# First up products of a chunk released by the gate's tanh, and one attention unit's weighing and transposes put at the last down step of the first network

## The edit

Two things are changed. At the first step of a chunk but the first, TensorE's first up product waits for the tanh of the gate of the step before, and for g_lo of the step before that, where it waited for g_lo of the step before. And the weighing, the transposes and the splitting of the transposed probabilities that stood in the slot of unit 14 (quanta 113, 115 and 116, under step 14) stand together at quantum 120, the first of step 15, ahead of its down products, on TensorE, ScalarE and VectorE alike. By the lags of the slots, these are the weighing of unit 12 and the transposes and the split of unit 13. The last chunk has no attention beside it and is left as it was in this.

```diff
@@ -74,6 +74,14 @@
     if c == NCH - 1:
         return []
     return [(off, n) for n in range(CHUNK_UNITS + W_LAG) for off in range(8) if slot_base(n) + off == q]
+
+
+def products_at(c, q):
+
+
+    late = (OFF_WEIGH, OFF_TRANSPOSE, OFF_PT)
+    moved = [(off, HOLE - 1) for off in late] if q == first_quantum(c, LAST_UP) and c < NCH - 1 else []
+    return [(off, n) for off, n in parts_at(c, q) if n != HOLE - 1 or off not in late] + moved
 
 
 
@@ -548,6 +556,8 @@
                         x_high((u - W_LAG) // GROUP)
                     if off == OFF_TRANSPOSE and n < CHUNK_UNITS:
                         normalise(u)
+                for off, n in products_at(c, q):
+                    u = CHUNK_UNITS * (c + 1) + n
                     if off == OFF_PT and 0 <= n - T_LAG < CHUNK_UNITS:
                         transposed_high(u - T_LAG)
 
@@ -854,7 +866,11 @@
                 if k == 0:
                     pe.wait_ge(w_ready, W_PARTS * (step + 1))
 
-                    wait_from(pe, g_ready, step if r == 0 else step - 1)
+                    if r == 0:
+                        wait_from(pe, squash_done, step)
+                        wait_from(pe, g_ready, step - 1)
+                    else:
+                        wait_from(pe, g_ready, step - 1)
                     if r == 0:
 
                         pe.wait_ge(x_ready, 2 * 8 * (c + 1) - 2)
@@ -915,7 +931,7 @@
                     last.then_inc(step_done, 1)
 
             def attention_at(c, q):
-                for off, n in parts_at(c, q):
+                for off, n in products_at(c, q):
                     u = CHUNK_UNITS * (c + 1) + n
                     if off == OFF_SCORE and n < CHUNK_UNITS:
                         score(u)
```

## The program it belongs to

```python
def _attn_ref(q, k, v, n_sink, window):          # q, k, v: 2 x 8 x 768 x 64
    scores = scale * np.matmul(q, k.transpose(0, 1, 3, 2))
    keep = is_sink | in_window                   # 4 sinks, window of 128
    scores = np.where(keep, scores, -1000000000.0)
    a = np.exp(scores - np.max(scores, axis=-1, keepdims=True))
    a = a / (np.sum(a, axis=-1, keepdims=True) + 1e-09)
    return np.matmul(a, v)

def _moe_ref(x, w_in, w_out):                    # 1536 x 512, hidden 2048
    h = x @ w_in
    g = h * (1.0 / (1.0 + np.exp(-1.702 * h)))
    return g @ w_out

def _moe2_ref(x, w_gate, w_val, w_out):          # hidden 1536
    gate = 1.0 / (1.0 + np.exp(-(x @ w_gate)))
    val = x @ w_val
    return gate * val @ w_out

# attention, heads joined to 1536 x 512, then the first network, then the second
```

## The kernel as it stood

| | before |
|---|---|
| time, median of three runs | 706.93 us (705.92 to 710.22) |
| span of the profiled execution | 704.6 us |
| TensorE matmul busy | 682.7 us (97%) |
| TensorE weight load busy | 561.9 us (80%) |
| ScalarE / GpSimd / VectorE busy | 394.1 / 358.3 / 269.3 us |
| TensorE's share of the chain that ended last | 87% |
| idle ahead of the L834 products with x_hi, whole span | 0.9 us, put down to issue |

### Its profile

How to read it: one execution, slowest core, us unless ns; L and a number is a source line. 1 busy time by engine, 2 the same in 40 slices (tenths; PEclk the granted TensorE clock), 3 DMA queues, 4 the chain that set the end, 5 groups by cost and what they waited for, 6 DMA issues and landing times.

```text
span 704.6 us, 10599 instructions
## 1 busy us (share of the span) xinstructions
PE 682.7 (97%) x3634; PEld 561.9 (80%) x3634; DVE 269.3 (38%) x753; ACT 394.1 (56%) x838; POOL 358.3 (51%) x423
## 2 busy tenths in 40 slices
PE   7878899999999999999999999999999999999997
PEld 5766788887888888788888788888878888788886
DVE  7687434434533333334344443234232222311112
ACT  4788466667666665476666666655444344433321
POOL 6556345556556454366556465443344555445530
PEclk9999999999999999999999999999999999999999
DMA  6533134244333232242343422311133233332001
GB/s 174 167 111 114 72 120 134 82 147 150 118 110 100 76 105 90 80 150 93 111 142 119 161 92 93 115 61 60 60 120 114 95 119 135 96 129 90 1 1 60
DMA packets 23798, 73.41 MB, mean 104 GB/s; under 512 B 3616, under 2 KB 3616, under 8 KB 23744
## 3 DMA queue, kind: packets, MB, share of 16 engines
q1 hardware_dynamic: 23424, 72.20, 31.5%
q10 hardware_dynamic: 320, 0.52, 0.3%
HBM read 69.57 MB, written 3.15 MB: 103 GB/s over the span
## 4 chain that ended last, share of the span: by engine, by line
PE 87%; DVE 1%; ACT 1%; issue 1%; ACTq 0%
PE ps L834 22%; PE ps L835 21%; PE ps L836 21%; PE ps L909 5%; PE ps L910 5%; PE ps L911 5%; PE ps L781 1%; PE ps L819 1%; PE ps L821 1%; PE ps L820 1%; PE ps L782 1%; PE ps L792 1%; PE ps L791 1%; PE ps L828 1%; DVE ps L659 0%
## 5 line engine op out<-in xcount | busy, mean ns | idle before, releaser
L386 POOL TENSOR_TENSOR w_lo<-w_raw,w_hi 128x256 fp32r<-128x256 f32 (+1 forms) x336 | 277.3, 857 | 270.2 <-ACT w_hi L435 269.7
L834 PE MATMUL ps<-x_hi,w_hi 128*128 128x512 f32 (+2 forms) x488 | 197.2, 404 | 0.9 <-issue 0.9
L835 PE MATMUL ps<-x_lo,w_hi 128*128 128x512 f32 (+2 forms) x488 | 189.9, 389 | 0.0
L836 PE MATMUL ps<-x_hi,w_lo 128*128 128x512 f32 (+2 forms) x488 | 189.3, 388 | 0.0
L435 ACT ACTIVATE w_hi<-w_raw 128x1024 fp32r<-128x1024 f32 (+1 forms) x84 | 104.3, 1241 | 42.2 <-PE ps L911 26.3
L659 DVE SCALAR_TENSOR_TENSOR ps<-squashed,ps 128x512 f32<-128x512 f32 x84 | 58.1, 692 | 152.5 <-PE ps L836 88.5
L459 ACT ACTIVATE g_hi<-ps 128x512 fp32r<-128x512 f32 x84 | 50.1, 597 | 111.1 <-DVE ps L659 111.1
L836 PEld LDWEIGHTS ps<-x_hi,w_lo 128*128 128x128 f32 x488 | 91.7, 188 | 19.6
L834 PEld LDWEIGHTS ps<-x_hi,w_hi 128*128 128x128 f32 x488 | 91.8, 188 | 14.9 <-issue 1.7
L835 PEld LDWEIGHTS ps<-x_lo,w_hi 128*128 128x128 f32 x488 | 92.1, 189 | 12.7
L834 PE MATMUL ps<-g_hi,w_hi 128*128 128x512 f32 x192 | 75.5, 393 | 2.6 <-DVE g_lo L664 2.5
(11 more groups left out here) (82 smaller groups left out, 970.1 us busy)
## 6 DMA issues: line engine op xcount, KB each, us to landing
w_raw<-in_w SPq DMA_DIRECT2D x36, 768.0 KB, 4.4
w_raw<-in_w SPq DMA_DIRECT2D x48, 512.0 KB, 3.3
q_raw<-in_q_t SPq DMA_DIRECT2D x48, 128.0 KB, 3.8
k_raw<-in_k_t SPq DMA_DIRECT2D x44, 128.0 KB, 3.6
v_raw<-in_v_t SPq DMA_DIRECT2D x12, 256.0 KB, 4.0
out_x<-out_sb SPq DMA_DIRECT2D x12, 256.0 KB, 2.5
k_raw<-in_k_t ACTq DMA_DIRECT2D x4, 128.0 KB, 3.7
v_sink_raw<-in_v_sink SPq DMA_DIRECT2D x2, 160.0 KB, 3.4
```

Source lines behind the costliest of these rows:

```text
L386: pool.tensor_tensor(w_lo[:, slot, at:at + part], w_raw[:, slot, at:at + part], w_hi[:, slot, at:at + part].bitcast(F32), ALU.subtract).th ...
L834: pe.matmul(ps[:, bank, to], hi, act_hi, start=first, stop=False, skip_group_check=True)
L835: pe.matmul(ps[:, bank, to], hi, act_lo, start=False, stop=False, skip_group_check=True)
L836: return pe.matmul(ps[:, bank, to], lo, act_hi, start=False, stop=last, skip_group_check=True)
```

## Expected

TensorE, busy for 97% of the span, was taken to bound the kernel. 1.1 us from the g_lo waits and 1.2 us from the chunk ends sum to 2.3 us, giving 704.6 us, between 702.9 and 706.6.

## Timing with the edit

Change in run time: -0.52%.

| | before | after |
|---|---|---|
| time, median of seven runs each | 706.93 us (705.03 to 710.22) | 702.91 us (702.06 to 704.21) |
| ratio, 95% interval | | 0.9948 (0.9930 to 0.9966) |
| span of the profiled execution | 704.6 us | 702.2 us |
| TensorE matmul busy | 682.7 us | 681.9 us |

The kernel is faster by 3.7 us (2.4 to 4.9), worked out as 706.93 us times what the ratio lacks to 1; the two medians alone are 4.0 us apart. TensorE has the same 3634 matmuls; its waits are fewer.

What follows compares the result with a forecast made beforehand.

Steps and rivals of the forecast that it cites:

- The frame: TensorE, busy for 97% of the span, bounds the kernel; the change only returns its idle time at four places.
- The chunk's end: Ahead of the next chunk's first up product, 0.59 us more than a steady step is lost; 1.2 us for two.
- the first network's last down step: The first down product's wait for g_lo, some 0.84 us lost in the first chunk, should go.
- The term that was too small: The second network's first gate product, needing x_lo, comes only about 0.55 us sooner; 1.1 us for two chunks.
- A second error: At the second network's first gate product, the first x_lo split ends 0.49 us before that product starts.
- The limit itself: x_lo splits, queued behind the moved split, begin little sooner, so the second network's first gate product gains only about 0.55 us.
- The slower way: Moved split on ScalarE delays the first network's output conversion; gate's products wait some 2 us in two chunks, near 709 us.

## Review

### Why the prediction was right, and which term was too small

The change made the kernel faster by 0.52% (ratio 0.9948; medians 706.93 and 702.91 us), because TensorE, busy for 97% of the span, no longer stands idle at two places in each of the first two chunks. With the shorter wait at the chunk's first up product alone the kernel took 704.57 us against 706.50 us (ratio 0.9978); with the moved attention work alone it took 703.97 us (ratio 0.9968); the product, 0.9946, agrees with the whole change's 0.9948.

- The frame held: the gain is bounded by TensorE's idle time at the places touched. The forecast was 704.6 us, from 702.9 to 706.6; the measured median of 702.91 us lies 0.01 us inside that range, and that it fell inside is in part luck, since the forecast gain of 2.3 us lies below the measured 3.7 us (2.4 to 4.9). The trace gives 3.2 us (twice 0.92 and twice 0.67 us), and so do executions with a mean granted clock of 1.000: their spans are 703.3 to 703.6 us before, 702.0 (one execution) with the shorter wait alone, 701.3 to 701.7 with the move alone and 700.3 (one execution) with both. So the change itself returns some 3.2 us, and the rest of the 3.7 us is within the noise.
- The chunk's end, forecast at 0.59 us each, returned 0.67 us: the last down product to the next chunk's first score fell from 6.34 to 5.67 us. The forecast counted the step ahead of the first up product (0.82 to 0.23 us) and left out that the matmul after a stop also starts late (0.31 us behind the first, not 0.23 us).
- At the first network's last down step the wait went altogether, as forecast, and it had the two causes that were named: the split of the transposed probabilities ahead of the gating multiply, and too little TensorE work ahead of the down product. The stretch from the score matmul under step 14, the step before it, to the down product's second matmul was 7.59 us. With the split moved alone, the gating multiply followed the tanh after 0.03 us and the stretch fell to 6.99 us; with the weighing moved alone it fell to 7.17 us; with everything moved, to 6.54 us, so by 1.05 us where the forecast counted 0.84 us.
- The term that was too small is what of this is kept. The forecast said that the four splits of the first network's output into x_hi and x_lo, now queued behind the moved split, "begin little sooner", so that only 0.55 us per chunk get through to the second network's first gate product. Kept were 0.92 us in both chunks (from that score matmul to the next one, 12.15 to 11.23 us). The x_lo splits begin 0.71 us sooner, counted from the score (8.95 to 8.24 us; in the second chunk 8.88 to 8.23 us), because, as the traces read, what releases them moved up with TensorE. In the first chunk of the kernel before they stood on ScalarE behind a weight conversion of 1.49 us; after, that conversion starts 0.48 us behind the start of the last down matmul of step 14, and this matmul comes 0.71 us sooner, with the weighing and the transposes gone from ahead of it (6.19 to 5.48 us). In the second chunk of the kernel before the conversion was already over, and x_hi started 0.43 us behind the start of the last matmul of the delayed down product itself:

```profile
393.29 1.49 ACT L435 ACTIVATE w_hi<-w_raw 128x1536 fp32r<-128x1536 f32 x1 [0.19 <-PE ps L836]
394.44 0.39 PE L836 MATMUL ps<-g_hi,w_lo 128*128 128x512 f32 x1
394.87 2.66 ACT L504 ACTIVATE x_hi<-ps 128x512 fp32r<-128x512 f32 x4
```

- A second error went the other way: the forecast let the gate's product use all 0.49 us between the end of the first x_lo split and its own start, but it follows that split after 0.22 us in the kernel after and with the split of the probabilities moved alone, so 0.27 us were to be had. With the 0.71 us and some 0.05 us from shorter x_lo splits this makes the 1.03 us by which the product comes sooner (10.11 to 9.08 us from the score); some 0.1 us of that is lost behind it, where TensorE starts again.
- The limit itself is real. With the split of the probabilities moved alone, nothing leaves TensorE's step 14, the x_lo splits begin at 8.94 us as before, the gate's product waits for them, and of 0.60 us only 0.21 us are kept.
- The slower way, in which the moved split holds up the splits of the output for some 2 us in each chunk, did not come: the moved split's ScalarE part took 0.37 us, and the splits began 0.7 us sooner all the same.

The Trainium skill (PSUM — Partial Sum Buffer, Engine vs sequencer instructions) says that the queues of ScalarE, VectorE and GpSimd are strictly first in, first out. The traces agree for VectorE: the gating multiply, ready with the tanh, started 0.65 us behind the tanh's end in the kernel before, with the split of 0.42 us ahead of it, and 0.03 us behind with that split moved away.

Not settled: that these earlier releases make the difference of 0.92 and 0.55 us is read from the starts in the traces of both chunks; no run held the conversion or the down product's release back by itself. In the first chunk of the kernel before, the conversion started 0.76 us behind the last down matmul of step 14, where it was 0.48 us in the second chunk and in the kernel after; the cause of these 0.28 us is open.

### What to carry to other kernels

Look for the place where a saturated engine waits on a chain through other engines, and put into that gap work of its own that stood just before it: the chain then starts sooner and the gap is filled, and taking foreign work out of the chain's queues adds to it. Before capping such a gain by the next consumer, ask what releases the head of that consumer's queue; if it is the engine that you have just made earlier, the queue moves with it. Here that was 0.71 us, which the forecast had at nearly nothing. Stops shorter than a matmul's record showed no idle time here (0.50 us from start to start against 0.23 us, with records of 0.39 us), so count from start to start.

### What the runs showed of the hardware

TensorE's clock fell behind a wait in one execution and not in another. In the profiled run of the kernel after, the first down product of all waited 1.14 us for g_lo and then ran at the lower level:

```profile
78.91 0.67 PE L846 MATMUL ps<-g_hi,w_hi 128*128 128x512 f32 x1 [1.14 <-DVE g_lo L674]
79.39 0.63 PE L847 MATMUL ps<-g_lo,w_hi 128*128 128x512 f32 x1
79.81 0.63 PE L848 MATMUL ps<-g_hi,w_lo 128*128 128x512 f32 x1
```

A matmul started every 0.43 us there, nearly twice the steady 0.23 us, until 82.4 us; that is the level of 1.2 GHz in place of 2.4 GHz. Eight such steps, each some 0.2 us too long, account for the 1.6 us which this execution lost against the kernel before between 70 and 167 us. The kernel before has a wait of 1.14 us at the same place and went on at a granted clock of 1.00, so the wait alone does not decide it; its own dip lay at 14 to 22 us (0.83 in the first half, 0.75 in the second), behind a wait of 1.95 us that ended at 16.19; the kernel after waited 2.43 us there, until 15.86, and kept the clock. The Trainium skill (TensorE: Matmul & The Clock Gate, What's actually happening) says that the clock is gated by how busy the array has been and takes two levels only; the two steps of 0.43 and 0.23 us agree with the two levels, and what sets the level is not shown here.

Such dips go with much of the spread between executions of one kernel. Of 23 later executions of the kernel before, the seven with a mean granted clock of 1.000 had spans of 703.3 to 703.6 us, and the four with 0.994 had 705.5 to 706.5 us.
